# GpSimd's split of the fifth and sixth token tile waits for VectorE's first four theta rests

### What does this kernel compute?

```python
def _moe_ref(x, w_theta, w_tok_r, w_tok_i, w_ch) -> np.ndarray:
    theta = x @ w_theta
    cos_t, sin_t = (np.cos(theta), np.sin(theta))
    zr = x * cos_t
    zi = x * sin_t
    yr = np.einsum('ts,bsd->btd', w_tok_r, zr)
    yi = np.einsum('ts,bsd->btd', w_tok_i, zi)
    y = yr + yi
    u = x + y
    return (u + np.maximum(u @ w_ch, 0.0)).astype(np.float32)

def reference(**kwargs):
    ...
    attn_out = _attn_ref(**attn_kwargs)
    B, H, S, D = attn_out.shape
    x = np.ascontiguousarray(attn_out.transpose(0, 2, 1, 3)).reshape(B, S, H * D)
    x = _moe_ref(x=x, **moe_kwargs)
    return _moe2_ref(x=x, **moe2_kwargs)
```

### Which lines change?

GpSimd gets one more wait, in the loop over token tiles 2 to 5: ahead of tile 4 it waits until `s_xtl[1]` is 2. VectorE raises that semaphore when it has made the rest of an odd x tile, so the wait ends when the rests of x tiles 1 and 3 are made, and with them, by VectorE's order, those of tiles 0 and 2. Nothing else is changed.

```diff
             for tile in range(2, TILES):
+                if tile == TILES - 2:
+                    pool.wait_ge(s_xtl[1], 2)
                 split_tok(tile)
```

### What did one profiled run look like?

The page is one execution under the profiler, slowest core; times in us unless marked ns, Lnnn a source line. Parts: engine busy times, 40 slices in busy tenths (PEclk is TensorE's granted clock), DMA queues, the critical chain, the costliest instruction groups (busy, mean ns, idle before and its releaser), DMA issues.

```text
span 415.9 us, 6948 instructions
## 1 busy us (share of the span) xinstructions
PE 403.8 (97%) x2616; PEld 359.4 (86%) x2616; DVE 214.5 (52%) x432; ACT 173.1 (42%) x440; POOL 188.1 (45%) x135
## 2 busy tenths in 40 slices
PE   3999999999999999999999999999999999999996
PEld 2788888887888999999999888888888899999885
DVE  6677777766779954223227474165064023323221
ACT  4677878785685353223220153152233311101220
POOL 4959889993004779686452000000000565433442
PEclk9999999999999999999999999999999999999999
DMA  7567554100001200140000510000011000000222
GB/s 246 225 202 292 186 198 141 46 2 2 6 0 13 90 2 0 39 164 2 0 2 0 216 51 1 2 0 0 0 48 52 2 0 2 0 0 11 91 101 101
DMA packets 9986, 26.35 MB, mean 63 GB/s; under 512 B 1248, under 2 KB 2528, under 8 KB 9952
## 3 DMA queue, kind: packets, MB, share of 16 engines
q1 hardware_dynamic: 8592, 21.71, 15.0%
q0 software_dynamic: 1072, 4.19, 3.0%
q10 hardware_dynamic: 288, 0.00, 0.0%
HBM read 22.76 MB, written 3.15 MB: 62 GB/s over the span
## 4 chain that ended last, share of the span: by engine, by line
PE 95%; DVE 2%; ACT 1%; DMA 1%; issue 1%; SPq 0%; DVEq 0%; ACTq 0%
PE ps L1176 25%; PE ps L1178 25%; PE ps L1177 25%; PE ps L1231 7%; PE ps L1198 5%; PE ps L1208 3%; PE ps L1246 1%; PE ps L1239 1%; PE ps L1210 1%; DMA k_raw<-in_k_t 1%; DVE ps L885 0%; DVE neg_max L891 0%; ACT probs L573 0%; DVE q_lo L849 0%; DVE xtl L904 0%
## 5 line engine op out<-in xcount | busy, mean ns | idle before, releaser
L1176 PE MATMUL ps<-tok_hi,zl 128*128 128x384 f32 x192 | 64.2, 334 | 0.0
L1178 PE MATMUL ps<-tok_hi,zh 128*128 128x384 f32 x192 | 64.1, 334 | 0.0
L1177 PE MATMUL ps<-tok_lo,zh 128*128 128x384 f32 x192 | 64.1, 334 | 0.0
L573 ACT ACTIVATE probs<-ps,neg_max 128x132 f32<-128x132 f32 (+1 forms) x96 | 35.6, 386 | 15.3 <-DVE neg_max L891 14.2
L1068 DVE TENSOR_TENSOR x_t<-ps,x_t 128x768 f32<-128x768 f32 x16 | 15.3, 955 | 51.1 <-PE ps L1178 51.0
L546 POOL DMA_DIRECT2D wo_raw<-in_moe_w_out x1 | 0.8, 788 | 85.2 <-PE ps L1178 85.2
L1176 PEld LDWEIGHTS ps<-tok_hi,zl 128*128 128x128 f32 x192 | 36.0, 188 | 0.3 <-issue 0.2
L1177 PEld LDWEIGHTS ps<-tok_lo,zh 128*128 128x128 f32 x192 | 36.0, 188 | 0.0
L1178 PEld LDWEIGHTS ps<-tok_hi,zh 128*128 128x128 f32 x192 | 36.0, 188 | 0.0
L541 POOL TENSOR_TENSOR vl<-vn_sb,vh 128x768 fp32r<-128x768 f32 x8 | 19.6, 2448 | 35.8 <-ACT vh L770 35.8
L514 POOL TENSOR_TENSOR zl<-cos_sb,zh 128x768 fp32r<-128x768 f32 x8 | 17.1, 2138 | 35.6 <-ACT zh L721 35.5
(11 more groups left out here) (142 smaller groups left out, 1096.8 us busy)
## 6 DMA issues: line engine op xcount, KB each, us to landing
tok_raw<-in_w_tok SPq DMA_DIRECT2D x6, 768.0 KB, 6.3
v_raw<-in_v_p SPq DMA_DIRECT2D x8, 384.0 KB, 3.0
out<-o_sb SPq DMA_DIRECT2D x12, 256.0 KB, 2.0
k_raw<-in_k_t SPq DMA_DIRECT2D x7, 394.0 KB, 4.0
q_raw<-in_q_t SPq DMA_DIRECT2D x7, 384.0 KB, 3.4
sp_raw<-in_w_sp SPq DMA_DIRECT2D x3, 768.0 KB, 6.2
in_raw<-in_moe_w_in POOLq DMA_DIRECT2D x1, 2048.0 KB, 8.4
th_raw<-in_moe_w_theta SPq DMA_DIRECT2D x1, 1024.0 KB, 7.9
```

The lines of the kernel that those rows point to most:

```text
L573: act.activation(probs[m % 4][:, cols, h], s_ps[m % 2][:, h, cols], ACT.Exp, bias=neg_max[:, m % 2, h:h + 1], accum_out=sums[:, m % GT, h: ...
L1176: pe.matmul(dst, w_lo, m_hi, start=first, stop=False)
L1177: pe.matmul(dst, w_hi, m_lo, start=False, stop=False)
L1178: return pe.matmul(dst, w_hi, m_hi, start=False, stop=last)
```

### How fast was the old version?

| | |
|---|---|
| time, median of 3 runs | 417.98 us (417.18 to 418.07) |
| the profiled execution, its time | 417.68 us |
| its span | 415.9 us |
| TensorE busy | 403.8 us (97%) |
| VectorE busy | 214.5 us (52%) |
| ScalarE busy | 173.1 us (42%) |
| GpSimd busy | 188.1 us (45%) |
| granted TensorE clock | 0.999 |

### What was predicted before the run?

It took TensorE (97% busy) to bound the kernel; 0.47 us, less perhaps 0.05, for the first rest and 0.23 us for the turned probabilities gave about 0.65 us of gain: 417.3 us, range 416.6 to 417.9.

### Faster or slower?

About level: a run takes 0.17% less time than it did.

The kernel with the change took 416.94 us (median), beside 417.78 us for the kernel before on the same chips: ratio 0.9983, 95% interval 0.9976 to 0.9990, that is 0.7 us less (0.4 to 1.0); the medians lie 0.84 us apart. One of the 22 runs with the change took 1023.2 us, for a reason that the record doesn't show, and the ratio leaves it out. The profiled execution took 416.55 us, with a span of 414.7 us and a granted clock of 0.999.

What follows compares the result with a forecast made beforehand.

Steps and rivals of the forecast that it cites:

- the main cause: At VectorE's first two theta rests: GpSimd's sixth-tile split makes the pair take 3.34 us, against 1.28 us with GpSimd idle.
- The two terms: TensorE's waits around its first theta tile: 0.47 us for the first rest, less perhaps 0.05, and 0.23 us for turned probabilities.
- The work that was moved: Two splits of 2.7 us move to about 100 to 106 us, costing 2 us, at most 4, absorbed by VectorE's idling.
- stretching: VectorE's rests run longer beside GpSimd's splits; late splits, stretched as the first pair was, lose 2 us, at most 4.
- The claim of slack behind: After the late splits' loss is absorbed, TensorE has no waits and carries the 0.65 us to the end.
- The way to slower: Late splits stretch the range reduction; cosines and later rests give TensorE some 1.5 us of waits, 418.9 us; slower chance 0.05.

### Why was the prediction right?

It forecast 417.3 us, in a range of 416.6 to 417.9 us; 416.94 us was measured, and 0.7 us of gain by the ratio (0.84 us by the medians) against 0.65 us forecast. The number and the main cause were right, two steps on the way were not. Part of the 0.4 us between the two times is the kernel before itself: 417.98 us at first, 417.78 us over more runs.

- **The main cause, as forecast.** VectorE's first two theta rests ran into GpSimd's split of the sixth token tile and came late, and TensorE, the engine that bounds the kernel (97% busy), stood for them. The first pair of rests went from 3.34 to 1.29 us, and both of TensorE's gaps (0.47 and 0.23 us) went. A kernel in which the sixth tile alone waits had the whole gain, 0.75 us (0.38 to 1.09). With the fifth and sixth tile split by one long subtraction (128 x 1536, 3.43 us), held so that it began 0.5 us ahead of the first rest, the kernel was 2.3 us slower by the medians (2.0 to 3.7 by the interval of the ratio), and the same instruction begun behind that rest made it 0.4 us faster (0.0 to 0.8).
- **The two terms.** The forecast added two gaps of TensorE. The wait for the first rest was put at 0.47 us, "less perhaps 0.05", and measured 0.40 us; what was left at that place is 0.06 us between TensorE's own instructions. The wait for the turned probabilities was put at 0.23 us and measured 0.24 us (0.64 less 0.40). Another 0.08 us, which the forecast didn't have, came mostly in the 24 products with v: in the chain of waits they took 1.53 us behind the gap and 1.46 us without it.
- **The work that was moved: one size and one step off.** The forecast said that the late splits would take 2 to 4 us from VectorE. They took 1.36 us: the loss of the first pair (2.06 us) had been taken for each pair, but the splits came at 98.4 to 103.9 us, not 100 to 106, and only the last subtraction met the rests. The forecast had this loss absorbed in the 2.38 us for which VectorE idles ahead of its seventh rest. That idle time absorbs nothing: it was 2.27 us with the change, and 2.25 to 2.46 us in the seven other kernels, in all of which the fifth and sixth rest were free (1.28 us for the pair). The trace names no engine that ends it; in the code the branch to the general path (`dve.If(by_general > 0)`) stands there, and whether the branch is its cause stays open. So the seventh rest was late in full: it began 17.03 us behind the first rest, against 15.70 us in the kernel where the sixth tile alone waits. What held was the other half of the argument, that TensorE wants this rest much later: its seventh theta tile began 2.6 us behind the rest's end, 3.8 us before the change. VectorE made up for most of the loss ahead of its first z product (x times the cosine), where it idled 1.19 us and no longer 2.12 us.
- **The step that failed: "stretching".** The forecast took a rest to be stretched by whatever of GpSimd's ran beside it, at a rate read from the first pair. The two engines take turns. Before, the first rest came while GpSimd's copy ran (94.12 to 94.94 us) and ended at 95.49 us; the second rest came while the subtraction ran (to 97.18 us) and ended at 97.73 us. In the kernel after, the fifth rest came while a subtraction ran to 103.88 us and ended at 104.43 us; behind the long subtraction, which ended at 97.10 us, a rest ended at 97.65 us. Each ends 0.55 us behind GpSimd's instruction, however long it had waited. In a kernel whose fifth subtraction waited for ScalarE's high part the rest began first, by 0.11 us: it took its free 0.69 us, and GpSimd's 1.82 us became 2.27 us. The total came out right since both views agree on the gain of taking GpSimd away; that agreement, and not the mechanism, carried the number. They part on what a badly placed wait costs: for the long subtraction ahead of the rest 1.0 us by slowing down and 2.3 us by turns, where 2.0 to 3.7 us were measured.
- **The claim of slack behind.** The forecast said that TensorE, without waits from there on, carries the gain to the end. It did, but with less room than was said: before the change a z rest (the rest of x times the cosine) ended at 150.40 us and TensorE's product behind it began at 150.54 us, and both came 1.1 us sooner with the change. In a kernel that splits the sixth tile at 127 us instead, beside a clamp of the range reduction, the same early gain was made and most of it lost again to a wait of 0.50 us at that point (ratio 0.9997, 0.9988 to 1.0005).
- **The way to slower.** It had the late splits reach TensorE with 1.5 us of new waits, and gave 418.9 us; 1.5 us on top of the forecast is 418.8 us, and the 1.5 us was worked out from no row. None of it came: behind 98 us the trace of the kernel with the change has no wait of TensorE. "Near 115.7 us" for the seventh rest's use is 115.6 us by its own sum; the trace before has 115.37 us.

The Trainium skill, "SBUF — State Buffer", section "Who interferes with whom", says that a VectorE instruction with two SBUF inputs contends with a GpSimd instruction that reads SBUF, that the port pair is an exclusive lock held for a whole instruction, and that order of issue decides who blocks. The traces agree, in both directions: 3.50 us for a rest behind a 3.43 us subtraction, 0.69 us for one that was first. The same section says that a VectorE instruction with at most one SBUF input, outside the modes that use two ports, stays free; the step of the range reduction that adds a PSUM tile to a scaled SBUF tile agrees: in the trace before it takes 672 to 682 ns each time, also at 127.2 us, where a z rest of GpSimd ran from 126.47 to 128.32 us.

### What carries over to other kernels?

Where two engines take turns at a port, look for the place where the bounding engine waits for the one that came second, and move the start of the other's instruction, not its amount: 0.5 us ahead of the first rest's start or 0.9 us behind it made 2.6 us here, by the medians. A wait on the last of the protected results does it without a new queue order, but the work must land where nobody is due, and a chain that meets its consumer to a tenth of a microsecond shows no wait in the trace until one disturbs it. In these runs one collision cost a rest less than the length of the GpSimd instruction that it met (2.8 us behind 3.43 us, 1.6 us behind 2.16 us), so short instructions are the safer ones beside a critical stretch.

### What did the runs show of the hardware?

- The time that VectorE or GpSimd stands for the other counts in the trace as the instruction's own duration and not as idle time: a rest of 128 x 512 shows as 0.69, 1.10, 2.32 or 3.50 us. The list of waits names VectorE as the releaser and never GpSimd; only the overlap in time tells.
- The clamp, a tensor-scalar with one SBUF input, took 0.76 us for its pair when free and 2.93 us beside a token split at 127 us, so this instruction stands for GpSimd too, unlike the step with one SBUF and one PSUM input. At 133.03 us in the trace before the pair took 3.56 us: its first clamp began 0.46 us ahead of a z rest but while GpSimd was issuing a DMA (132.50 to 133.46 us), and it ended behind the z rest all the same.
- GpSimd's subtraction of 128 x 1536 took 3.43 us against 2 x 1.82 us for its halves.
